# Linear attention ahead of two mixture layers: the six levels of a step in two packed groups, from own copies of queries and keys

### What is the reference?

```python
for t in range(S):
    state = alpha[:, :, t, :, None] * state + einsum('bhd,bhe->bhde', k[:, :, t], v[:, :, t])
    y[:, :, t] = einsum('bhd,bhde->bhe', q[:, :, t], state)
x = y as (3072, 384)
x = (sigmoid(x @ w_gate) * (x @ w_val)) @ w_out          # 384 -> 1536 -> 384
out = sum over e of p[:, e:e+1] * (relu(x @ w1[e]) @ w2[e])   # 4 experts, 384 -> 1024 -> 384
```

### Which lines change?

Of the 21 steps outside the prologue, levels 0 to 2 are now multiplied in one go (`low_levels`) and levels 3 to 5 in another (`high_levels`). Each group's products are packed side by side in one PSUM bank; the output and its transpose have a second bank, the transposed keys and the state a third. So that Q and K can move on before the products of a level are made, each level has its own copy of the right halves of Q and of the left halves of K, in three sets of buffers; ScalarE makes both. VectorE's keeps of levels 0 to 2 now take 32 partitions at a time, only where the level has entries. A step's tasks lie at fixed distances from its place: one place per 12 dense groups, in the first tile one per 8 or 9. The prologue keeps its old form, without the first three levels of step 3.

```diff
+PLACES, FIRST_PLACES = (-31, -19, -7, 5, 17, 29, 41, 53), (3, 12, 20, 29, 41, 53)
+BEFORE = ((PREP, 0, -7), (COPY, 0, -5), (MOVE, 0, -4), (COPY, 1, -4), (MOVE, 1, -3), (COPY, 2, -2), (NEARP, 0, -1))
+BEFORE_FAST = ((PREP, 0, -5), (COPY, 0, -3), (MOVE, 0, -3), (COPY, 1, -2), (MOVE, 1, -2), (COPY, 2, -1), (NEARP, 0, -1))
+SELF = ((MOVE, 2, 0), (LOW, 0, 0), (KEEP, 0, 0), (KEEP, 1, 0), (KEEP, 2, 0), (COPY, 3, 0), (MOVE, 3, 1), (COPY, 4, 1), (MOVE, 4, 2), (COPY, 5, 3))
+AFTER = ((NEARS, 0, 3), (MOVE, 5, 4), (NEART, 0, 4), (HIGH, 0, 6), (RECT, 3, 7), (RECT, 4, 7), (RECT, 5, 8))
+AFTER_FAST = ((NEARS, 0, 3), (MOVE, 5, 3), (NEART, 0, 4), (HIGH, 0, 5), (RECT, 3, 6), (RECT, 4, 6), (RECT, 5, 7))
+PRECEDING = ((TRK, 0, 0), (YOUT, 0, 0), (KN, 0, 0), (YNAT, 0, 0), (DECAY, 0, 0), (TRX, 0, 2), (XT, 0, 3))
...
+            put(STATE, j - 1, 0, place + (5 if fast else 6))
+            put(ADD, j - 1, 0, place + (6 if fast else 7))
...
+        KL = [AT[1][:, 0:PAIRS, :], AT[1][:, PAIRS:H, :]]
+        def columns_of(sc, level):
+            return (QX[0], QX[1], QX_last)[level % 3], KL[level % 3] if level % 3 < 2 else A[sc % 2]
...
+            def low_levels(i, sc):
+                bank = PS[:, att_bank0 + LEVEL_BANK, :]
+                pe.wait_ge(columns_ready, per_later(i, sc, LEVELS, MASKED))
+                wait_count(pe, high_kept, per_later(i, sc, LEVELS - MASKED, 0))
+                for level in range(MASKED):
+                    cols, keys = columns_of(sc, level)
+                    for a in range(PAIRS):
+                        at = level * C + a * LW
+                        for c in range(LANES):
+                            mine, right = slice(LW * c, LW * (c + 1)), slice(LW // 2 * c, LW // 2 * (c + 1))
+                            mm = pe.matmul(bank[mine, at:at + LW].rearrange("s (g t) -> s g t", g=2), keys[0:R, a, mine],
+                                           cols[0:R, a, :, right], start=True, stop=True)
+                    mm.then_inc(products_done, 1)
...
+            def copy_columns(i, sc, level):
...
+                    act.wait_ge(products_done, per_later(i, sc, LEVELS, level - 2))
+                to, keys = columns_of(sc, level)
+                spread_heads(p, to, level, None)
+                left = halves(KQ[p][0:R, 1], 2 << level)[:, :, :, 0, :]
+                nc.scalar.activation(halves(keys[0:R], 2 << level)[:, :, :, 0, :], left, ACT.Copy).then_inc(columns_ready, 1)
...
+            def keep_low(i, sc, level):
...
+                for c in range(LANES):
+                    mine = slice(LW * c, LW * (c + 1))
+                    to = level_columns(AT[0][mine, :, mine], level)
...
+                    new = PS[mine, att_bank0 + LEVEL_BANK, level * C:(level + 1) * C].rearrange("s (g n r) -> s g n r", g=H, r=r)
+                    if level == 0:
+                        done = dve.tensor_tensor(to, new, where, ALU.mult)
+                    else:
+                        done = dve.copy_predicated(to, where.bitcast(I32), new)
+                done.then_inc(low_kept, 1)
...
+                elif kind == MOVE:
+                    dve.wait_ge(columns_ready, per_later(i, sc, LEVELS, level + 1))
```

More of the change, by code:

```diff
@@ L48 @@
 LW = C // LANES
-TILED = LEVELS - 2
 N = B * S
@@ new lines @@
+PREP, COPY, MOVE, LOW, KEEP, HIGH, RECT = "prepare", "copy", "move", "low levels", "keep", "high levels", "rectangle"
+KN, YNAT, DECAY, ADD, XT, NEARP, NEARS, NEART = "keep k", "keep y", "decay state", "add state", "keep x", "near products", "near sums", "near terms"
+GROUPS1 = 3 * FC1
+PLACES, FIRST_PLACES = (-31, -19, -7, 5, 17, 29, 41, 53), (3, 12, 20, 29, 41, 53)
+BEFORE = ((PREP, 0, -7), (COPY, 0, -5), (MOVE, 0, -4), (COPY, 1, -4), (MOVE, 1, -3), (COPY, 2, -2), (NEARP, 0, -1))
+BEFORE_FAST = ((PREP, 0, -5), (COPY, 0, -3), (MOVE, 0, -3), (COPY, 1, -2), (MOVE, 1, -2), (COPY, 2, -1), (NEARP, 0, -1))
@@ new lines, in attention_slots, with put @@
+def attention_slots(first_tile):
+    slots = [[] for _ in range(GROUPS1)]
+    def put(kind, j, level, slot):
+        if 0 <= slot < GROUPS1:
+            slots[slot].append((kind, j, level))
+    for n, place in enumerate(FIRST_PLACES if first_tile else PLACES):
+        j = n if first_tile else n - 2
+        fast = first_tile and j < STEPS_T
+        for kind, level, after in (BEFORE_FAST if first_tile and j <= STEPS_T else BEFORE) + SELF + (AFTER_FAST if fast else AFTER):
+            if j or not first_tile or (kind, level) not in ((COPY, 0), (NEARP, 0)):
+                put(kind, j, level, place + after)
+        if j or not first_tile:
+            for kind, level, after in PRECEDING:
+                put(kind, j - 1, level, place + after)
+            put(STATE, j - 1, 0, place + (5 if fast else 6))
+            put(ADD, j - 1, 0, place + (6 if fast else 7))
+    for slot in slots:
+        slot.sort(key=lambda t: (ORDER.index(t[0]), t[1], t[2]))
@@ L121 @@
 FIRST_SLOTS = attention_slots(True)
-SEQUENCE = [task for slot in SLOTS for task in slot if task[0] not in (PREP, SCALE)]
-ATT_BANKS = 3
+LEVEL_BANK, STATE_BANK, Y_BANK = range(3)
 FIRST = []
@@ L170, in first_bank, with bank_of, before_in_bank @@
 def first_bank(n):
[L172 to L201, removed]
+    return FIRST_BANKS[n % len(FIRST_BANKS)]
+def bank_of(task):
+    return first_bank(FIRST.index(task))
+def before_in_bank(task):
+    n = FIRST.index(task)
+    same = [m for m in range(n) if first_bank(m) == first_bank(n)]
+    return FIRST[same[-1]] if same else None
 def dense_groups(first_tile_next):
@@ L219, in per_step, with per_later @@
     return i * (CHUNKS * per) + (sc * per + extra)
[L222 to L227, removed]
+def per_later(i, sc, per, extra):
+    return per_step(i, sc, per, extra - STEPS_T * per)
 def per_state(i, sc, extra):
@@ L349, in attention_moe_program @@
         step_buffers(1)
+        TOT.append({2 << n: sb(f"TOT{2 << n}_0", [P, PAIRS, HC >> n]) for n in range(LEVELS + 1)})
+        TOT.append(dict(TOT[0]))
+        TOT[1][C] = sb(f"TOT{C}_1", [P, PAIRS, HC >> LEVELS])
+        QX_last = sb("QX_last", [P, PAIRS, 2, HC])
         Kn = sb("Kn", [P, PAIRS, R])
@@ L732, in keep_warm, with transpose_k, transpose_y @@
                     pe.matmul(bank[:, 0:C], idle[:], idle[:], start=True, stop=True)
+            def transpose_k(i, sc, bank, done):
+                for a in range(PAIRS):
+                    mm = pe.transpose(bank[:, a * R:(a + 1) * R], KQ[buffer_of(i, sc)][0:R, 1, a, :], ident[0:R, 0:R])
+                mm.then_inc(done, 1)
+            def transpose_y(i, sc, bank):
+                pe.wait_ge(y_ready, per_step(i, sc, 1, 1))
+                for n in range(KD):
+                    mm = pe.transpose(bank[:, n * P:(n + 1) * P], ynat_of(i, sc)[:, n * P:(n + 1) * P], ident[:])
+                mm.then_inc(trx_done, 1)
@@ new lines, in state_product, with first_task @@
+            def state_product(i, sc, bank):
+                pe.wait_ge(kn_ready, per_state(i, sc, 1))
+                for a in range(PAIRS):
+                    for g in range(2):
+                        mine = slice((2 * a + g) * D, (2 * a + g + 1) * D)
+                        for rows in state_rows(i, sc, g):
+                            mm = pe.matmul(bank[rows, mine], Kn[:, a, rows], V[buffer_of(i, sc)][:, 0, mine], start=True, stop=True)
+                mm.then_inc(state_done, 1)
+            def first_task(kind, sc, level):
+                if not in_use(kind, sc):
+                    return
+                bank = PS[:, att_bank0 + bank_of((kind, sc, level)), :]
+                before = before_in_bank((kind, sc, level))
+                if before:
+                    pe.wait_ge(*kept_first(*before))
+                keep_warm(bank, AT[STEPS_T - 1][:, 0, :] if level < 3 and sc == 0 else ones, WARM.get((kind, sc, level), 0))
+                if kind == LVL:
+                    pe.wait_ge(qx_ready[sc], level + 1)
+                    for a in range(PAIRS):
+                        cols = QX[sc][0:R, a]
+                        dst = bank[:, a * C:(a + 1) * C].rearrange("s (g t) -> s g t", g=2)
+                        if level < LEVELS - 1:
+                            for c in range(2):
+                                mine, right = slice(HB * c, HB * (c + 1)), slice(HC // 2 * c, HC // 2 * (c + 1))
+                                mm = pe.matmul(dst[mine, :, right], KQ[sc][0:R, 1, a, mine], cols[:, :, right], start=True, stop=True)
+                        else:
+                            mine = slice(HC * (a % 2), HC * (a % 2 + 1))
+                            mm = pe.matmul(dst[mine], KQ[sc][0:R, 1, a, 0:HC], cols, start=True, stop=True)
+                    mm.then_inc(level_done[sc], 1)
+                elif kind == TRK:
+                    pe.wait_ge(kq_ready[sc], LEVELS)
+                    transpose_k(0, sc, bank, trk_done)
+                elif kind == YOUT:
+                    pe.wait_ge(rect_kept[sc], LEVELS - MASKED)
+                    if sc:
```

(129 more changed lines are left out.)

344 lines of the change are left out of this document (148 added, 196 removed).

### What did one profiled run look like?

The page is one execution under the profiler, slowest core; times in us unless marked ns, Lnnn a source line. Parts: engine busy times, 40 slices in busy tenths (PEclk is TensorE's granted clock), DMA queues, the critical chain, the costliest instruction groups (busy, mean ns, idle before and its releaser), DMA issues.

```text
span 1360.0 us, 33183 instructions
## 1 busy us (share of the span) xinstructions
PE 1342.0 (99%) x12834; PEld 1240.8 (91%) x12834; DVE 851.2 (63%) x1362; ACT 738.2 (54%) x1502; POOL 961.7 (71%) x925
## 2 busy tenths in 40 slices
PE   7999999999999999999999999999999999999999
PEld 6899999999999999998999999999989999999998
DVE  8886646565665655245666666657665666666666
ACT  6655545464555545346555565555656555555552
POOL 6775546454555557388898989887987777877772
PEclk9999999999999999999999999999999999999999
DMA  9431312222131221002101010101030101011001
GB/s 332 126 113 57 113 57 94 75 88 82 57 112 57 92 73 41 13 13 70 36 26 45 24 47 23 47 23 46 24 116 24 47 24 47 23 37 33 23 12 70
DMA packets 42424, 83.72 MB, mean 62 GB/s; under 512 B 5824, under 2 KB 31168, under 8 KB 42304
## 3 DMA queue, kind: packets, MB, share of 16 engines
q1 hardware_dynamic: 42304, 82.01, 18.8%
HBM read 77.28 MB, written 4.72 MB: 60 GB/s over the span
## 4 chain that ended last, share of the span: by engine, by line
PE 92%; DVE 4%; issue 1%; ACT 1%; DMA 1%; POOL 0%; SPq 0%; POOLq 0%; DVEq 0%; ACTq 0%
PE PS L926 29%; PE PS L915 24%; PE PS L821 21%; PE PS L831 11%; PE PS L755 2%; PE PS L788 1%; PE PS L784 1%; DVE KQ L1251 1%; PE PS L767 1%; DMA KQ<-in_qka 1%; PE PS L772 1%; PE PS L802 1%; PE PS L797 0%; PE PS L759 0%; ACT QX L1021 0%
## 5 line engine op out<-in xcount | busy, mean ns | idle before, releaser
L1534 DVE SCALAR_TENSOR_TENSOR acc<-PS,prob,acc 128x384 f32<-128x384 f32 x360 | 221.9, 616 | 208.9 <-PE PS L926 208.9
L1021 ACT ACTIVATE QX<-KQ 48x256 f32<-48x256 f32 x288 | 120.8, 420 | 105.3 <-DVE KQ L1251 89.3
L1153 ACT ACTIVATE mixed<-PS 128x512 f32<-128x512 f32 x192 | 112.5, 588 | 89.8 <-PE PS L915 89.1
L1251 DVE TENSOR_TENSOR KQ<-KQ,TOT 112x512 f32<-112x512 f32 (+1 forms) x126 | 124.5, 1010 | 36.2 <-PE PS L767 20.2
L1376 DVE TENSOR_TENSOR hid<-PS,hid 128x384 f32<-128x384 f32 x96 | 53.2, 554 | 120.4 <-PE PS L821 111.8
L1181 ACT ACTIVATE mixed<-mixed 128x512 f32<-128x512 f32 x192 | 118.3, 616 | 0.0
L1618 POOL TENSOR_TENSOR hs1l<-hid,hs1h 128x384 fp32r<-128x384 f32 x48 | 57.6, 1200 | 69.8 <-ACT hs1h L1040 69.7
L1618 POOL TENSOR_TENSOR hs0l<-hid,hs0h 128x384 fp32r<-128x384 f32 x48 | 56.1, 1168 | 70.6 <-ACT hs0h L1040 70.6
L1180 ACT ACTIVATE H_1h<-mixed 128x512 fp32r<-128x512 f32 x32 | 20.3, 634 | 131.0 <-DVE mixed L1508 131.0
L1036 ACT ACTIVATE hid<-PS 128x384 f32<-128x384 f32 x96 | 47.1, 491 | 59.2 <-PE PS L821 54.1
L1585 POOL TENSOR_TENSOR row<-row 128x384 f32<-128x384 f32 x24 | 24.8, 1034 | 76.4 <-DMA V<-in_v 76.4
(11 more groups left out here) (536 smaller groups left out, 4998.0 us busy)
## 6 DMA issues: line engine op xcount, KB each, us to landing
row<-in_rows SPq DMA_DIRECT2D x24, 768.0 KB, 4.4
KQ<-in_qka SPq DMA_DIRECT2D x24, 672.0 KB, 4.7
rawA<-in_w SPq DMA_DIRECT2D x32, 384.0 KB, 3.0
rawB<-in_w SPq DMA_DIRECT2D x32, 384.0 KB, 3.2
V<-in_v SPq DMA_DIRECT2D x24, 384.0 KB, 4.8
out_y<-acc SPq DMA_DIRECT2D x24, 192.0 KB, 2.4
raw<-in_w_gate SPq DMA_DIRECT2D x3, 768.0 KB, 14.5
raw<-in_w_val SPq DMA_DIRECT2D x3, 768.0 KB, 12.4
```

What stands on the lines that cost most here:

```text
L1021: done = nc.scalar.activation(QX[p][rows, :, g, :].rearrange("d a (n t) -> d a n t", t=2 << level), right, ACT.Copy)
L1153: nc.scalar.activation(mixed[:, COPIED[g], :], PS[:, hidden_banks[HIDDEN[g]], :], ACT.Copy).then_inc(copied, 1)
L1251: dve.tensor_tensor(x, x, y, ALU.mult).then_inc(kq_ready[p], 1)
L1534: dve.scalar_tensor_tensor(out=to, in0=result, scalar=weight, in1=to, op0=ALU.mult, op1=ALU.add).then_inc(acc_ready, 1)
```

### How fast was the old version?

| what | value |
|---|---|
| time, median of 3 | 1363.22 us (1361.96 to 1363.3) |
| span of the profiled execution | 1360.0 us |
| TensorE busy | 1342.0 us (99%) |
| VectorE busy | 851.2 us (63%) |
| ScalarE busy | 738.2 us (54%) |
| GpSimd busy | 961.7 us (71%) |
| granted TensorE clock, every slice | 0.9 or more |

### What was expected?

TensorE was taken to bound the kernel, busy 84.19 of 85 us where the change acts. From 1363 us, 15 us saved by fewer bursts and 4 us added for stalls gave 1352 us, range 1343 to 1363.

### What happened to the run time?

New time over old: 1.064, so slower.

The changed kernel takes 1449.6 us (median of 4, 1448.8 to 1451.9) against 1363.1 us for the kernel before: ratio 1.064, 95% interval 1.062 to 1.065. It is 86.5 us slower. The forecast was 1352 us, with a range of 1343 to 1363.

The account below looks back on a forecast made before the run.

Parts of the forecast that it names:

- The slack of a dense group's value chain: In the steady tiles, dense groups' values have slack of three groups, 4.7 us, so few stalls were expected.
- The first tile: Slots are eight or nine a step against a 14 us chain of copies and moves; 3 us of stalls were allowed.
- The gain: In 21 steps outside the prologue, two bursts fewer at 0.36 us each save 0.72 us a step, 15 us in all.
- VectorE's keeps: Three full-height keeps become twelve of 32 partitions, by estimate 1 us more in a step.
- ScalarE's work: Six key copies a step at about 0.42 us add 2.5 us; busy share goes from about 0.5 to 0.65.
- The opposite case in the forecast: ScalarE and VectorE deliver hidden values late; TensorE waits 0.9 us every step, ending at 1370 us; chance of slower 0.17.

### Why was the prediction wrong?

The change took the attention's narrow products from four bursts a step to two and let VectorE and ScalarE run ahead with moves and copies. The forecast was 11 us less; the kernel became 86.5 us slower.

**The main cause is the order of the queues on ScalarE and VectorE, more than the work on them.** Each of these engines ran its entries in the order of its program. The Trainium skill says the same of the hardware: in "TensorE: Matmul & The Clock Gate", in the table at its head, ScalarE, VectorE and GpSimd have strictly first-in, first-out queues; the trace agrees, with ScalarE idle for 4.59 us, up to 391.5 us, ahead of a copy that could not start, while the sigmoid of a gate group that had ended at 389.3 us stood behind it. In the new schedule a copy waits for a move, the move stands behind twelve keeps, and the gated layer's sigmoid stands behind the copy. With ScalarE's dense operation put ahead of the attention's copies in each slot, VectorE's hidden product ahead of the move, and no work changed, the kernel took 1405.4 us: 44 us back. Six tiles behind the first took 437.6 us before, 502.5 us after and 450.6 us with that order, so 52 of the 65 us that they lost were queue order. With only one move put ahead of two keeps it took 1426.0 us.

**The step that failed: "The slack of a dense group's value chain is three groups, 4.7 us, so in the steady tiles I expect few stalls".** The slack was compared with the added work (1 us of keeps, 0.42 us a copy), as if a ready operation could start when its engine was free. It should have been compared with the longest time for which an entry ahead of it can wait. Such an entry stood still for 4.6 us with ScalarE idle, and the sigmoid came 3.3 us late. The largest waits were ones that the forecast had not priced: the first gate group of a tile stood still for the transposed output, which is behind the same entries, for 23.4 us in the six tiles, against 17.1 us for the sigmoid and the hidden product. Busy shares did not show this: ScalarE is at 54% and VectorE at 62% of the span in both kernels, within a point. With the 126 key copies left out (53 us of ScalarE's work; the products then read old data) and the order kept, the kernel still took 1428.2 us.

**Stalls cost more than their length.** TensorE idled 52.3 us in the six tiles, up from 1.6 us. But the same matmuls, in the same order, also took 450.2 us there, against 427.1 us once the order of the queues was mended and the clock was never at half. Taken matmul by matmul, 14.0 of these 23.1 us lie in the stretches at half clock, 33.7 us in all. The other 9.1 us lie in the first matmuls behind a stop. Behind the stop that ended at 396.96 us the first matmul counts with its whole 0.42 us; in a running stream each follows 0.17 us behind the one before it, and only that much is added. TensorE stopped for 4.17 us up to 396.96 us. Busy time by stretch of two us around it, kernel after:

```profile
394.00:396.00 2.00, 0.00 (x0) 0.00 (x0) 0.07 (x1) 1.81 (x5) 1.00 (x1) 1.00 0.00 0
...
398.00:400.00 2.00, 2.00 (x8) 2.00 (x7) 2.00 (x3) 0.02 (x1) 1.93 (x2) 0.50 0.00 0
...
402.00:404.00 2.00, 2.00 (x100) 1.92 (x93) 0.56 (x1) 0.53 (x1) 1.69 (x6) 1.00 0.59 190
```
At 398 to 400 us the granted clock is 0.50, that is 1.2 of 2.4 GHz, with TensorE busy throughout. The Trainium skill, "TensorE: Matmul & The Clock Gate", section "What's actually happening", says that the clock is passed at half rate after idling and released by activity; the trace agrees, with 0.50 behind the stop and 1.00 from 402 us. Not every stop did this: behind the next one, 2.9 us up to 412.7 us, the clock stayed at 1.00, and with the order mended TensorE idled 23.4 us in the six tiles, 2.1 us at most at a time, with the clock at 1.00 throughout.

**The first tile was mis-sized.** The forecast took 3 us of stalls off the gain, "together with a little elsewhere"; the tile takes 103.4 us in place of 76.8 us, 26.6 us more. TensorE idled 25.0 us in it, up from 2.3 us, and the clock was at half for 17.5 us, which can cost 8.7 us at most. By the program, all three sets of copies serve every step, so the copies for level 0 of a step need the high products of the step before, and steps follow one another at the length of the chain. The low levels' bursts start 24 to 29 us apart in the first tile of the changed kernel, where eight or nine dense groups at 1.56 us are 12 to 14 us and a step's narrow products some 5 us. Reordering did not shorten it (107.6 us); leaving out the key copies did, to 98.2 us in the changed order and 101.6 us with the dense operation first, against 107.6 us. So the key copies are 5 to 6 us of it; that they count by lengthening the chain is argued and not shown. How the remaining 20 us divide between the closer places, the rest of the chain and the splitting of weights that goes on beside them was not tried.

**The gain was real.** The forecast took 0.36 us for each of two bursts fewer a step, 0.72 us a step. At full clock in both, the six tiles' 6954 matmuls were busy 435.9 us before and 427.1 us with the dense operation first: 8.9 us in 18 steps, 0.49 us a step. This is a lower bound, as the second kernel still had 24 stops there, each of which adds some 0.2 us of busy time by its first matmul, some 5 us by this estimate; the forecast's 0.72 us may well have been right. Against it stands a cost that the forecast did not have: TensorE paused inside the long burst six times, for 1.4 to 2.0 us and 9.6 us in all, at places where the program has no wait.

**What held, and what did not.** VectorE's keeps: 0.29 us for each of twelve, 3.5 us a step, against 0.68 and twice 0.71 us, so 1.4 us more where 1 us was estimated. But all of VectorE's work grew by 2.3 us a step (292.8 against 250.8 us in the six tiles), which the forecast had wrong: three operations that prepare a step took 1.05, 1.23 and 1.32 us in place of 0.41, 0.62 and 0.68 us. The move of queries and keys hints at why: in the six tiles of the changed kernel all 57 that ran with GpSimd idle took 0.69 us, and the 17 that ran with GpSimd busy throughout took 1.39 us in the median. In their new places the three operations ran with GpSimd busy for 88% of their time or more. That alone is not the whole condition, as one of them took 0.68 us in the kernel before with GpSimd busy for three quarters of it. What part of the loss this made, no run shows. ScalarE's work grew by 1.5 us a step (257.5 against 229.9 us), less than the 2.5 us forecast; the key copy itself took 0.42 us as forecast.

On the keeps, the Trainium skill, "VectorE: DVE Perf Modes", section "The TRN2 errata — SBUF-src ops pay a fixed extra latency per instruction", says that operations with a source in SBUF (here the mask) pay a fixed latency each, many small ones many times; the trace agrees that a part is fixed, as an operation with a quarter of the elements per partition took 294 ns and not a quarter of 711 ns; it does not show that this part comes from the mask.

The opposite case in the forecast, which ended at 1370 us, came nearest: dense values delivered late behind attention work. But it had blocks of work there, not an engine standing idle behind its own queue, and 0.9 us a step; idle time alone was 2.8 us a step more (50.7 us in 18 steps), with the lower clock on top.

### What carries over to other kernels?

When two streams of work share in-order engines, compare a dense operation's slack with the longest wait that any entry ahead of it can have, not with the work that is added; put the operation that feeds the bottleneck ahead of entries that may wait. Work that "runs ahead" shortens nothing if its chain of copy and move is as long as the step; for this kernel that is argued from the first tile. When an engine that sets the end starts to idle for several us at a time, look for the lower clock behind the stops as well.

### What did the runs show of the hardware?

TensorE paused inside the burst of output and low-level products with nothing to wait for. Timeline rows of TensorE in the changed kernel (in brackets the pause ahead of the instructions):

```profile
191.51 0.33 PE L804 MATMUL PS<-QX_last,KQ 112*32 112x32 f32 x14 [1.96 <-issue]
...
420.19 0.27 PE L804 MATMUL PS<-QX_last,KQ 112*32 112x32 f32 x7 [1.44 <-issue]
...
504.59 0.28 PE L804 MATMUL PS<-QX_last,KQ 112*32 112x32 f32 x10 [1.52 <-issue]
```
The pauses, 0.2 to 2.2 us long, came at L804 in all six kernels that have the long burst, in 6 to 10 of the 21 steps. Six of them recurred behind the same instruction of the same step (14, 38, 7, 31, 10 and 33 instructions left of the burst), whatever else was changed around them. The burst is 196 matmul instructions in most steps: 4 transposes, 96 for the output, 96 for three levels.

```profile
q8 instruction: 1, 0.02, 20.0%
```
The first pause above ended at 191.51 us, 2.2 us behind that start. All 45 pauses at L804 of the six kernels ended 2.2 to 2.9 us behind the start of such a packet, and the kernel before has one pause of 0.8 us at its level products, 2.4 us behind one. By this timing TensorE stood still for its own instructions there. Why these packets came too late and others in time is not shown; no run changed the supply itself.

With the output's products moved one dense group ahead of the levels' (bursts of 100 and 96 instructions, 1409.4 us), no such pause was left. One of 1.4 us at the output's products in the first tile is of another kind: the changed kernel paused 1.9 us at the same line there, and no packet of that queue started in the 13 us ahead of either one's end. Length alone is not the condition: the pause in the kernel before came in a burst of 128, with 8 instructions left.
